# Attention's first pair of heads: order and engines of q's, k's and the gates' preparation

**Trace summary.** How to read it: one execution, slowest core, us unless ns; L and a number is a source line. 1 busy time by engine, 2 the same in 40 slices (tenths; PEclk the granted TensorE clock), 3 DMA queues, 4 the chain that set the end, 5 groups by cost and what they waited for, 6 DMA issues and landing times. The chain is left out here.

```text
span 1187.8 us, 19092 instructions
## 1 busy us (share of the span) xinstructions
PE 1092.2 (92%) x6132; PEld 914.4 (77%) x6132; DVE 580.8 (49%) x1240; ACT 443.3 (37%) x919; POOL 476.8 (40%) x516
## 2 busy tenths in 40 slices
PE   1989989999599999999999999999289999999996
PEld 1878878888588888888888888887168888888885
DVE  1889988888543333333333333333471528580510
ACT  2677777776331211121111211111144334444332
POOL 3678888887200000000000000000134868886752
PEclk9999999999899999999999999999689999999998
DMA  6799999987120000000000000002272535662100
GB/s 146 183 235 243 244 228 274 227 229 185 59 90 18 19 19 19 18 18 18 18 18 18 18 18 18 27 9 100 83 256 82 170 116 177 202 210 75 56 24 0
DMA packets 66956, 123.68 MB, mean 104 GB/s; under 512 B 9946, under 2 KB 21506, under 8 KB 66886
## 3 DMA queue, kind: packets, MB, share of 16 engines
q1 hardware_dynamic: 62278, 111.27, 33.2%
q0 software_dynamic: 4608, 11.51, 3.2%
HBM read 70.60 MB, written 16.23 MB: 73 GB/s over the span
## 5 line engine op out<-in xcount | busy, mean ns | idle before, releaser
L757 POOL DMA_INDIRECT idlist<-ids,pos x18 | 18.9, 1050 | 448.9 <-DVE pos L997 448.9
L942 DVE TENSOR_TENSOR gs<-pg,sig 128x512 f32<-128x512 f32 x54 | 37.3, 691 | 243.3 <-ACT sig L880 243.3
L880 ACT ACTIVATE sig<-pg 128x512 f32<-128x512 f32 x54 | 32.3, 598 | 247.2 <-PE pv L794 247.2
L358 PE MATMUL heads_out<-v_hl,pTH 128*128 128x208 f32 x480 | 121.5, 287 | 0.0
L360 PE MATMUL heads_out<-v_hl,pTL 128*128 128x208 f32 x480 | 115.6, 275 | 0.0
L1421 DVE CAST wH<-w_raw 128x1024 fp32r<-128x1024 f32 x56 | 49.2, 879 | 128.7 <-PE ph L1269 84.9
L1428 DVE TENSOR_TENSOR wL<-w_raw,wH 128x1024 fp32r<-128x1024 f32 x64 | 92.6, 1456 | 2.0 <-ACT wH L1349 2.0
L360 PEld LDWEIGHTS heads_out<-v_hl,pTL 128*128 128x128 f32 x480 | 92.4, 193 | 0.0
L358 PEld LDWEIGHTS heads_out<-v_hl,pTH 128*128 128x128 f32 x480 | 92.3, 192 | 0.0
L337 PE MATMUL turned<-ident,probs 128*128 128x128 f32 (+1 forms) x480 | 75.7, 266 | 16.9 <-DVE pTL L506 15.2
L791 PE MATMUL pg<-gvH,xH 128*128 128x512 f32 x216 | 89.1, 413 | 1.4 <-DVE xL L950 1.4
(11 more groups left out here) (189 smaller groups left out, 2842.5 us busy)
## 6 DMA issues: line engine op xcount, KB each, us to landing
w_raw<-w SPq DMA_DIRECT2D x64, 512.0 KB, 4.3
kH_st<-kH SPq DMA_DIRECT2D x64, 144.0 KB, 2.8
kL_st<-kL SPq DMA_DIRECT2D x64, 144.0 KB, 3.0
gv_raw<-gv_chunks SPq DMA_DIRECT2D x12, 512.0 KB, 5.4
v_raw<-v_pairs SPq DMA_DIRECT2D x16, 320.0 KB, 3.8
y_mid<-yr SPq DMA_DIRECT2D x18, 264.0 KB, 2.1
q_raw<-q_pairs SPq DMA_DIRECT2D x16, 288.0 KB, 3.7
k_raw<-k_pairs SPq DMA_DIRECT2D x16, 288.0 KB, 5.0
```

The source lines that it names most:

```text
L358: pe.matmul(out[:, 0:WIDE], pTH[g % 2][:, part], values, start=False, stop=False, skip_group_check=True)
```

**Starting point.**

- time, median of 3: 1192.25 us (1190.75 to 1196.47)
- profiled execution's own time: 1189.54 us
- its span: 1187.8 us
- PE busy over the span: 1092.2 us (92%)
- DVE / ACT / POOL busy: 49% / 37% / 40%
- attention's middle, 110 to 150 us: PE busy 37.98 of 40.00 us, DMA share 0.92
- 8 to 24 us: PE busy 0.00, DVE 2.27, ACT 3.88, POOL 7.39 us
- loads of q_raw and k_raw, median from issue to landing: 3.7 and 5.0 us
- first issues of q_raw and k_raw: 0.82 and 1.28 us
- k_raw's landings before 40 us, shortest / longest: 3.2 / 5.3 us

**Reference program.**

```python
scores = scale * np.matmul(q, k.transpose(0, 1, 3, 2))    # scale = 1/8, causal mask after it
a = np.exp(scores - scores.max(-1, keepdims=True))
a /= a.sum(-1, keepdims=True) + 1e-09
local = np.matmul(a, v)
q_p = np.where(q > 0, q, np.exp(q) - 1.0) + 1.0           # phi
mem_out = einsum(q_p, M_prev) / (einsum(q_p, z_prev) + 1e-06)
g = 1.0 / (1.0 + np.exp(-beta))
x = g * mem_out + (1 - g) * local
return _moe2_ref(x=_moe_ref(x=x, ...), ...)
```

**Change tried.** For the first pair alone: ScalarE starts with q's high part as soon as q has landed (q and k have a semaphore each) and computes the gates' exponent after phi's high part; VectorE computes both rests and makes the gates' values after phi's sum; stacks are counted by head, TensorE waits for six at each head's first tile, and SyncE issues the first head's as their sources come ready; the two copies of k's rest for head 0 are issued from ScalarE's queue. The waits for the cleared pads move from SyncE's and ScalarE's start to TensorE's start and ScalarE's first exponent.

```diff
@@ -153,14 +154,32 @@
                 if n > 0:
                     sp.wait_ge(qk_split, n)
                     sp.wait_ge(phi_ready, n)
-                sp.dma_start(q_raw[:, :], q_pairs[n]).then_inc(qk_loaded, 16)
-                sp.dma_start(k_raw[:, :], k_pairs[n]).then_inc(qk_loaded, 16)
+                sp.dma_start(q_raw[:, :], q_pairs[n]).then_inc(q_loaded, 16)
+                sp.dma_start(k_raw[:, :], k_pairs[n]).then_inc(k_loaded, 16)
 
             def load_v(n):
                 if n > 0:
                     sp.wait_ge(v_split, n)
                 sp.dma_start(v_raw[:, :, :, :], v_pairs[n]).then_inc(v_loaded, 16)
                 sp.dma_start(mz_raw[:, :, :], mz_pairs[n]).then_inc(v_loaded, 16)
+
+            def stack_rows(a, dst, first, second):
+                to, head = dst[0][a], slice(a * D, (a + 1) * D)
+                for rows, src in ((slice(0, D), first), (slice(D, P), second)):
+                    if src is not None:
+                        sp.dma_start(to[rows, 0:S].bitcast(F32), src[head, :].bitcast(F32)).then_inc(qk_stacked[a], 16)
+
+            def stack_first():
+                sp.wait_ge(qk_high, 1)
+                stack_rows(0, q_st, qH, None)
+                sp.wait_ge(qk_high, 2)
+                stack_rows(0, kH_st, kH, kH)
+                sp.wait_ge(split_chain, 1)
+                stack_rows(0, q_st, None, qL)
+                sp.wait_ge(qk_split, 1)
+                stack_rows(1, q_st, qH, qL)
+                stack_rows(1, kH_st, kH, kH)
+                stack_rows(1, kL_st, kL, kL)
 
             def stack_qk(n):
                 sp.wait_ge(qk_split, n + 1)
@@ -170,8 +189,10 @@
                     head = slice(a * D, (a + 1) * D)
                     for dst, first, second in ((q_st, qH, qL), (kH_st, kH, kH), (kL_st, kL, kL)):
                         to = dst[n % 2][a]
-                        sp.dma_start(to[0:D, 0:S].bitcast(F32), first[head, :].bitcast(F32)).then_inc(qk_stacked, 16)
-                        sp.dma_start(to[D:P, 0:S].bitcast(F32), second[head, :].bitcast(F32)).then_inc(qk_stacked, 16)
+                        sp.dma_start(to[0:D, 0:S].bitcast(F32), first[head, :].bitcast(F32)
+                                     ).then_inc(qk_stacked[a], 16)
+                        sp.dma_start(to[D:P, 0:S].bitcast(F32), second[head, :].bitcast(F32)
+                                     ).then_inc(qk_stacked[a], 16)
...
@@ -198,9 +219,10 @@
 
             load_qk(0)
             load_v(0)
-            sp.wait_ge(pads_ready, PADS)
             for n in range(-1, PAIRS):
-                if n + 1 < PAIRS:
+                if n + 1 == 0:
+                    stack_first()
+                elif n + 1 < PAIRS:
                     stack_qk(n + 1)
                 if n + 2 < PAIRS:
                     load_qk(n + 2)
...
             def split_qk(n):
+                if n == 0:
+                    pool.wait_ge(qk_split, 1)
+                    return
                 pool.wait_ge(qk_high, 2 * n + 1)
                 pool.tensor_tensor(qL[:, :], q_raw[:, :], qH[:, :].bitcast(F32), ALU.subtract).then_inc(split_chain, 1)
...
@@ -304,8 +329,8 @@
                 h, i = g // NT, g % NT
                 n, a = h // 2, h % 2
                 bank = SCORE_BANKS[a][i] * 512
-                if a == 0 and i == 0:
-                    pe.wait_ge(qk_stacked, 16 * QK_STACKS * (n + 1))
+                if i == 0:
+                    pe.wait_ge(qk_stacked[a], 16 * QK_STACKS * (n + 1))
...
             pe.wait_ge(consts_ready, 5)
+            pe.wait_ge(pads_ready, PADS)
             for g in range(STEPS + 4):
...
-            act.wait_ge(beta_loaded, 16)
-            act.activation(gtmp2[:, :], gtmp[:, :], ACT.Exp, scale=-1.0).then_inc(gate_exp, 1)
+            def gate_exponent():
+                act.wait_ge(beta_loaded, 16)
+                act.activation(gtmp2[:, :], gtmp[:, :], ACT.Exp, scale=-1.0).then_inc(gate_exp, 1)
 
             def scale_k(n):
-                act.wait_ge(qk_loaded, 32 * (n + 1))
+                act.wait_ge(k_loaded, 16 * (n + 1))
                 act.activation(k_raw[:, :], k_raw[:, :], ACT.Copy, scale=D ** -0.5).then_inc(k_scaled, 1)
 
             def high_q(n):
+                act.wait_ge(q_loaded, 16 * (n + 1))
                 if n > 0:
-                    act.wait_ge(qk_stacked, 16 * QK_STACKS * n)
+                    for a in range(2):
+                        act.wait_ge(qk_stacked[a], 16 * QK_STACKS * n)
...
-            act.wait_ge(pads_ready, PADS)
+            def stack_low_k():
+                act.wait_ge(qk_split, 1)
+                for rows in (slice(0, D), slice(D, P)):
+                    act.dma_start(kL_st[0][0][rows, 0:S].bitcast(F32), kL[0:D, :].bitcast(F32)
+                                  ).then_inc(qk_stacked[0], 16)
+
+            high_q(0)
             scale_k(0)
-            high_q(0)
             high_k(0)
             phi_negative(0)
+            stack_low_k()
             phi_exponent(0)
             high_phi(0)
+            gate_exponent()
+            act.wait_ge(pads_ready, PADS)
             for g in range(STEPS + 2):
                 if g < STEPS:
                     exponent(g)
@@ -470,13 +507,22 @@
                     dve.memset(phi_st[i][a][:, S:W].bitcast(F32), 0.0).then_inc(pads_ready, 1)
             for i in range(4):
                 dve.memset(probs[i][:, S:W], 0.0).then_inc(pads_ready, 1)
-            dve.wait_ge(gate_exp, 1)
-            dve.tensor_scalar(gtmp2[:, :], gtmp2[:, :], 1.0, None, ALU.add).then_inc(gate_chain, 1)
-            dve.wait_ge(gate_chain, 3)
-            dve.reciprocal(gates[:, :, 1], gtmp2[:, :]).then_inc(gate_chain, 1)
-            dve.wait_ge(gate_chain, 4)
-            dve.tensor_scalar(gates[:, :, 0], gates[:, :, 1], -1.0, 1.0, ALU.mult, ALU.add).then_inc(gate_chain, 1)
-            dve.wait_ge(gate_chain, 5)
+
+            def gate_values():
+                dve.wait_ge(gate_chain, 2)
+                dve.wait_ge(gate_exp, 1)
+                dve.tensor_scalar(gtmp2[:, :], gtmp2[:, :], 1.0, None, ALU.add).then_inc(gate_chain, 1)
+                dve.wait_ge(gate_chain, 3)
+                dve.reciprocal(gates[:, :, 1], gtmp2[:, :]).then_inc(gate_chain, 1)
+                dve.wait_ge(gate_chain, 4)
+                dve.tensor_scalar(gates[:, :, 0], gates[:, :, 1], -1.0, 1.0, ALU.mult, ALU.add).then_inc(gate_chain, 1)
+                dve.wait_ge(gate_chain, 5)
+
+            def split_first():
+                dve.wait_ge(qk_high, 1)
+                dve.tensor_tensor(qL[:, :], q_raw[:, :], qH[:, :].bitcast(F32), ALU.subtract).then_inc(split_chain, 1)
+                dve.wait_ge(qk_high, 2)
+                dve.tensor_tensor(kL[:, :], k_raw[:, :], kH[:, :].bitcast(F32), ALU.subtract).then_inc(qk_split, 1)
 
             def phi_sum(n):
                 dve.wait_ge(phi_exp, n + 1)
@@ -533,7 +579,9 @@
                 dve.tensor_tensor(coef[h % 2][:, :, :], rden[:, :, :],
                                   gates[:, h:h + 1, :].to_broadcast([P, NT, 2]), ALU.mult).then_inc(coef_ready, 1)
 
+            split_first()
             phi_sum(0)
+            gate_values()
             for g in range(STEPS + 8):
                 if g < STEPS:
                     row_max(g)

```

More of the change, by code:

```diff
@@ L102, in attention_program @@
         heads_out = [pb(f"heads_out{i}", [P, 512]) for i in range(2)]
-        qk_loaded = sem("qk_loaded")
+        q_loaded = sem("q_loaded")
+        k_loaded = sem("k_loaded")
         v_loaded = sem("v_loaded")
@@ L120, in attention_program @@
         phi_split = sem("phi_split")
-        qk_stacked = sem("qk_stacked")
+        qk_stacked = [sem(f"qk_stacked{a}") for a in range(2)]
         phi_stacked = sem("phi_stacked")
@@ L139, in attention_program @@
         block = ctx.enter_context(nc.Block())
-        QK_STACKS, PHI_STACKS = 12, 4
+        QK_STACKS, PHI_STACKS = 6, 4
         GV_FROM = 2
```

**Effect.** Faster: a run takes 0.84% less time than it did.

The change takes the kernel from 1192.15 us (median of 4) to 1182.08 us (median of 4, 1180.66 to 1183.33): ratio 0.9916, 95% interval 0.9897 to 0.9936. A second series of the same kernel gave 1184.73 us against 1190.18, ratio 0.9952, 0.9935 to 0.9968. The intervals only touch, so the first difference of 10.1 us probably flatters the change; over both series the medians are 1183.33 us of 15 runs and 1190.75 us of 21, 7.4 us apart. The profiled execution took 1181.67 us, its span is 1180.0 us against 1187.8, 7.8 us less.

What follows compares the result with a forecast made beforehand. The prediction took TensorE, busy 37.98 of 40.00 us in attention's middle, to bound the kernel from its first score on. Its terms, 12.5 - 3.5 - 2 = 7 us, gave 1185.5 us, range 1182 to 1190.

Steps and rivals of the forecast that it cites:

- An earlier start of TensorE should shift everything behind it: In attention's middle TensorE is busy 37.98 of 40.00 us, so an earlier first score matmul should move all later work.
- First score near 11.6 us: TensorE's first score matmul, at 24.08 us before, was to start near 11.6 us, 12.5 us earlier.
- the landing of ScalarE's two copies: On ScalarE's queue at the start, the last copy of k's rest was to land 3.3 us after its issue.
- not near 8: At the start, after three ScalarE passes of 0.68 us and a VectorE subtraction, the rests were forecast ready near 8 us.
- Second k load issued at 13.0: On SyncE, behind all stacks of both heads, the second pair's k load was to be issued at 13.0 us, against 22.03.
- Landed 5.1 us later: The second pair's k load, issued at 13.0 us, was to land at 18.1, against 27.10 before.
- 3.5 us of the gain lost in the wait for that load: ScalarE's second k scaling, between exponents 0 and 1, waits for the load: exponent 1 only 9 us earlier, 3.5 us lost.
- a gain of 12.5: The forecast advance in us of TensorE's first score, before deductions for the k load and the clock.
- landed near 20.6: The phi stacks' copies in the first pair were to land near 20.6 us, before they are wanted.
- 2 us for a clock that rises late: TensorE's clock rising late after the pause would run about 4.5 us more work at slow durations, costing some 2 us.
- The sum of 7 us: Whole-kernel gain: 12.5 for the first score, less 3.5 for the k load wait and 2 for the clock.

**Why the time came out as it did, and where the prediction failed.**

Main cause: the change brings the second pair's k load forward, and the end follows that load. The likely carrier is a chain of preparation that runs through attention. One turn of it is: the k load is used, ScalarE and GpSimd split, SyncE issues twelve stack copies, and only then the next k load. In the kernel before that took 17.45 us from the load issued at 22.03 to the next at 39.48: 5.07 until k is used, 4.14 to the first stack, 8.24 to the next load. Its last two points (timeline of the kernel before, SyncE's queue):

```profile
31.24 0.47 SPq L173 DMA_DIRECT2D q_st<-qH  x1
...
39.48 0.70 SPq L157 DMA_DIRECT2D k_raw<-k_pairs  x1
```

TensorE's pairs take about as long in the same profile, 16.8 to 19.3 us from the first maximum of one to that of the next, so it can't run far ahead of the chain. The change moved the use of that load from 27.10 to 20.12 us, 6.98 us, and the time fell by 7.4 us over both series. The other kernels fit as well. Their use of k moved by 3.54, 2.67, 8.83, 7.23, 7.08 and 3.89 us (the gates' part of the change alone, on the kernel before; the change with the gates put back first; with beta's load replaced by zeros; with TensorE waiting for all twelve copies; with exponents 1 to 3 ahead of the wait for the load; with that and the load itself late). By the ratios, times 1191.8 us, they gained 4.4, 2.7, 10.2, 6.3, 6.2 and 3.9 us, each by 2 to 3.4 us either way. The first score fits badly: it moved by 6.97 us with the gates put back first, where 2.7 were gained, and by 10.18 us with the load late, where 3.9 were gained.

How the advance is carried through attention is argued, not shown. In single profiles it isn't kept as it is: the use of k was 6.98 us earlier for the second pair, 5.35 for the fifth and 7.84 for the last in the change, and with exponents 1 to 3 put ahead it was 7.08 us for the second and 4.02 for the last. ScalarE did not wait for every k load either: in the kernel before it waited at eight of the fourteen scalings behind the second pair's, 7.1 us in all. Two other carriers stay untested. ScalarE runs most exponents of a pair behind the scaling of k, so they move with the load in every kernel. And the DMA engines were busy 0.91 to 0.94 of the time from 60 to 250 us before, so a load that comes earlier also starts earlier what these engines have to move. No run changed the order or the bytes of a later pair.

What of the change made the load earlier: ScalarE no longer stands for beta until 9.39 us, and the rests, now on VectorE at 0.76 us each instead of 1.40 on GpSimd, and copies issued as their sources come ready take the path from there. With the gates put back first the rest of the change gave 2.7 us; the gates' part alone, on the kernel before, gave 3.4 us by the medians; their sum, 6.1 us, is near the whole. What VectorE's rests, the early copies and the two copies on ScalarE's queue bring was not tested one by one.

Point by point:

- "An earlier start of TensorE should shift everything behind it": this is the reason that failed. With the first score 3.9 us later (TensorE waiting for all twelve stack copies) the kernel took 0.9947 of before, the change itself 0.9952 in its second series. The start of the scores had slack. The k load had little or none: with its use held back by 3.19 us, and the first score and exponents 1 to 3 kept, the time went from 1184.60 to 1187.93 us, 2.3 us by the ratios.
- "First score near 11.6 us": it came at 14.04. The term that failed is the landing of ScalarE's two copies: from the last one's issue to the score it was taken as 3.3 us and took 6.9, because beta's load held the DMA engines. Without that load it was 4.1 us and the score came at 11.45. That this is near 11.6 is partly luck: the rests were ready near 6.5 us and not near 8.
- "Second k load issued at 13.0": 13.18. "Landed 5.1 us later": it was used 6.94 us after its issue. Without beta's load that was 4.92 us, which fits copies still queued behind beta.
- "3.5 us of the gain lost in the wait for that load": exponent 1 moved 3.05 us less than the first score, nearly the size. But the stalled exponent isn't a loss from a gain of 12.5; with exponents 1 to 3 put ahead of the wait nothing was gained (1184.60 against 1184.73 us). There TensorE stood 3.56 us for the copies of phi, the memory part, instead, until 22.80 us; the forecast had them landed near 20.6, before they are wanted.
- "2 us for a clock that rises late": failed. The fast durations came no later in the work than before. The granted clock was at 0.50 later, from 42.5 to 46.0 us in the second pair, after ScalarE had stood 3.26 us for the next k load and TensorE 2.72 us behind it. By an estimate from these rows, half the clock for 3.5 us is 1.75 us less work of TensorE. Whether any of that lasted is open: the kernel with exponents 1 to 3 ahead of the wait had no dip there (granted clock 1.00 from 35 to 48 us), but a longer one at 0.50 from 20.9 to 31.1 us, and took the same time.
- The sum of 7 us and 1185.5 us are near the measured 7.4 us of both series, and the first series' 1182.08 is at the low edge of the range. Errors cancelled: the forecast put the first score 12.5 us earlier where 10.04 were measured, took off 2 us for a clock that did not rise late, and took off 3.5 us for the k load, which led near the right quantity, the load's own shift, for a wrong reason. The profile could have told it: ScalarE waited for a k load again and again there, and SyncE had the next k load behind twelve copies every time.

**What to carry to other kernels.**

When a software pipeline's producers form a chain of their own, from one load through splits and copies to the next load, compare its turn with the consumer's. In this kernel they were about equal, and the prologue was worth what it brought the chain's second load forward, not what it brought the first matmul forward. And before moving transfers into a stretch that was idle, look at what already lies in the DMA engines there.

**What the runs showed of the hardware that was not expected.**

- A broadcast load of 16 KB from GpSimd (beta, 32 packets) took 3.0 us of each of the sixteen DMA engines on average (18.3% of 11 us, 2.0 us, in the profile of the repeated series), and two copies on another queue landed in 6.2 us beside it and in 3.5 us without it (medians).
- ScalarE's table load of 1.28 us isn't always first: it stood at 0.81 us where one wait comes before the first activation (for beta, or for q), and at 4.85 us, behind the landing of k, where two do (for the pads and for the loads).
- TensorE's granted clock fell to 0.50 between 12 and 60 us in six of the nine profiles, at other times in each: not at all in the kernel before, from 42.5 to 46.0 us in the change, and from 21.0 to 24.4 and from 41.4 to 44.8 us in the same kernel repeated. The row shows 1.00 also where TensorE's first matmuls run at the long durations, such as the 0.48 us at 33.12 in the kernel before, so it is read together with the durations.
- Two series of one kernel differ: ratios 0.9916 of 4 runs and 0.9952 of 11, with intervals that only touch. A difference of 4 us here needs both kernels in one series.
